# Transposes placed between the matmuls of the scores and of the values on TensorE

**Profiler page.** One profiled execution on the slowest core, in us unless ns is written; L12 is line 12 of the kernel. 1 busy time (PEld: TensorE's weight loads), 2 busy tenths in 40 slices (PEclk: granted clock), 3 DMA queues, 4 the chain that ended last, 5 costly groups with the idle time before them and its releaser, 6 DMA issues.

```text
span 854.6 us, 13061 instructions
## 1 busy us (share of the span) xinstructions
PE 822.7 (96%) x4656; PEld 768.9 (90%) x4656; DVE 527.5 (62%) x766; ACT 386.6 (45%) x673; POOL 311.6 (36%) x188
## 2 busy tenths in 40 slices
PE   4899999999998999999999999999999999999998
PEld 3788889889887999999988989999999999899896
DVE  2889999999998578780044434347878303443433
ACT  2687887887887343432222222234344222222222
POOL 3323433432411445454432323234545533232231
PEclk8799999999999999999999999999999999999999
DMA  9935635635520021212122122142121222221212
GB/s 212 204 83 126 148 82 119 148 84 116 112 57 1 25 71 52 68 37 74 56 75 74 52 71 68 42 148 74 49 74 37 62 61 74 74 65 57 74 37 75
DMA packets 99667, 68.76 MB, mean 80 GB/s; under 512 B 31921, under 2 KB 87729, under 8 KB 99633
## 3 DMA queue, kind: packets, MB, share of 16 engines
q1 hardware_dynamic: 97824, 67.34, 29.9%
q10 hardware_dynamic: 1808, 0.98, 0.5%
HBM read 45.10 MB, written 3.15 MB: 56 GB/s over the span
## 4 chain that ended last, share of the span: by engine, by line
PE 85%; ACT 9%; DVE 3%; DMA 1%; issue 1%; SPq 0%
PE psum L1024 22%; PE psum L1026 22%; PE psum L1025 22%; PE psum L902 8%; PE psum L977 5%; ACT prob L535 4%; ACT pt_hi L509 4%; PE psum L953 2%; PE psum L956 2%; DVE negmax L687 1%; DVE pt_lo L680 1%; DMA kb<-bits 1%; DMA raw_k<-k 1%; DVE o_sum L726 0%; PE psum L925 0%
## 5 line engine op out<-in xcount | busy, mean ns | idle before, releaser
L458 POOL TENSOR_TENSOR w_lo<-w_raw,w_hi 128x1024 fp32r<-128x1024 f32 x74 | 177.4, 2398 | 270.1 <-ACT w_hi L559 270.1
L1024 PE MATMUL psum<-x_hi,w_hi 128*128 128x384 f32 x640 | 214.7, 335 | 1.7 <-DVE gf L850 1.7
L1026 PE MATMUL psum<-x_hi,w_lo 128*128 128x384 f32 x640 | 214.2, 335 | 0.0
L1025 PE MATMUL psum<-x_lo,w_hi 128*128 128x384 f32 x640 | 214.0, 334 | 0.0
L559 ACT ACTIVATE w_hi<-w_raw 128x1024 fp32r<-128x1024 f32 x74 | 78.4, 1060 | 173.2 <-PE psum L1026 173.1
L821 DVE RECIPROCAL expg<-expg 128x768 f32<-128x768 f32 x24 | 118.9, 4953 | 40.0 <-ACT expg L599 40.0
L1024 PEld LDWEIGHTS psum<-x_hi,w_hi 128*128 128x128 f32 x640 | 120.1, 188 | 4.4 <-issue 2.3
L1025 PEld LDWEIGHTS psum<-x_lo,w_hi 128*128 128x128 f32 x640 | 120.2, 188 | 1.3
L1026 PEld LDWEIGHTS psum<-x_hi,w_lo 128*128 128x128 f32 x640 | 120.1, 188 | 0.0
L680 DVE TENSOR_TENSOR pt_lo<-psum,pt_hi 128x384 fp32r<-128x384 f32 x192 | 98.0, 552 | 16.6 <-ACT pt_hi L509 15.5
L848 DVE TENSOR_SCALAR neg<-psum,alpha_c 128x384 f32<-128x384 f32 x64 | 39.3, 614 | 103.6 <-PE psum L1026 103.6
(11 more groups left out here) (93 smaller groups left out, 1230.9 us busy)
## 6 DMA issues: line engine op xcount, KB each, us to landing
w_raw<-moe_w_in SPq DMA_DIRECT2D x30, 256.0 KB, 2.8
w_raw<-moe_w_out SPq DMA_DIRECT2D x30, 256.0 KB, 2.9
w_raw<-moe_w_gate SPq DMA_DIRECT2D x24, 256.0 KB, 3.0
w_raw<-moe_w_val SPq DMA_DIRECT2D x24, 256.0 KB, 3.3
w_raw<-moe_w_out SPq DMA_DIRECT2D x32, 192.0 KB, 2.6
ka<-tk_hi SPq DMA_DIRECT2D x30, 192.0 KB
raw_k<-k SPq DMA_DIRECT2D x16, 192.0 KB, 3.3
raw_v<-v SPq DMA_DIRECT2D x8, 384.0 KB, 3.4
```

Source lines behind the costliest of these rows:

```text
L458: nc.gpsimd.tensor_tensor(w_lo[:, slot, :], w_raw[:, slot, :], w_hi[:, slot, :].bitcast(fp32), ALU.subtract).then_inc(wlo_ok, 1)
L1024: nc.tensor.matmul(dst, ah, bh, start=first and n == 0, stop=False)
L1025: nc.tensor.matmul(dst, ah, bl, start=False, stop=False)
L1026: ins = nc.tensor.matmul(dst, al, bh, start=False, stop=last and n == len(pairs) - 1)
```

**Timings so far.**

- median of 3 runs: 855.34 us (855.26 to 856.02)
- the profiled execution: 856.38 us, span 854.6 us
- granted TensorE clock, mean: 0.991 of full speed
- TensorE matmul busy (PE): 822.7 us (96%)
- TensorE weight load busy (PEld): 768.9 us (90%)
- VectorE (DVE): 527.5 us (62%)
- ScalarE (ACT): 386.6 us (45%)
- GpSimd (POOL): 311.6 us (36%)
- chain of waits that ended last: PE 85%, ACT 9%, DVE 3%, DMA 1%

**Task.**

```python
def _attn_ref(q, k, v, proj):          # q, k, v: (2, 8, 768, 64), proj: (64, 6)
    scale = 1.0 / np.sqrt(D)
    q_bits = (np.einsum('bhsd,dk->bhsk', q, proj) > 0).astype(np.int64)
    k_bits = (np.einsum('bhsd,dk->bhsk', k, proj) > 0).astype(np.int64)
    powers = 2 ** np.arange(n_bits)
    q_bucket = np.sum(q_bits * powers, axis=-1)
    k_bucket = np.sum(k_bits * powers, axis=-1)
    mask = q_bucket[:, :, :, None] == k_bucket[:, :, None, :]
    scores = scale * np.matmul(q, k.transpose(0, 1, 3, 2))
    scores = np.where(mask, scores, -1000000000.0)
    attn = np.exp(scores - np.max(scores, axis=-1, keepdims=True))
    attn = attn / (np.sum(attn, axis=-1, keepdims=True) + 1e-09)
    return np.matmul(attn, v)

def _moe_ref(x, w_gate, w_val, w_out):        # x: (1536, 512), d_ff 1536
    g = x @ w_gate
    return (g * (1.0 / (1.0 + np.exp(-g))) * (x @ w_val)) @ w_out

def _moe2_ref(x, w_in, w_out, alpha):         # d_ff 2048
    h = x @ w_in
    return (np.maximum(h, 0.0) + alpha * np.minimum(h, 0.0)) @ w_out

# reference: _moe2_ref(_moe_ref(tokens of _attn_ref))
```

**Modification.** The functions that issue transposes, scores, values and the further units become generators that yield after each instruction (a projection after its six). `run` exhausts one; `between` issues one instruction of the second after each of the first, and then what is left of the second. For each tile the upper three transposes of `prob` are issued as before; the lower three alternate with the first score matmuls (transpose, score, transpose, score, transpose, score, score). A further unit of q, k or the inverses alternates with the four matmuls of the values (value, transpose, value, transpose, value, transpose, value); projections stay behind the values. The waits for the PSUM banks of both units of `prob` now stand ahead of the upper transposes. The matmuls and transposes themselves, and the other engines' programs, are the same.

```diff
--- before.py
+++ after.py
@@ -898,9 +898,12 @@
                 return psum[:, bank(unit), :]
 
             def transposes(u, tiles):
+
                 for n, tile in enumerate(tiles):
                     ins = nc.tensor.transpose(u[:, n * P:n * P + P], tile, ident[:, :])
-                ins.then_inc(ring_full, 1)
+                    if n == len(tiles) - 1:
+                        ins.then_inc(ring_full, 1)
+                    yield
 
             def turned(unit):
 
@@ -908,7 +911,7 @@
                 raw, landed = (raw_q, q_in) if kind == "q" else (raw_k, k_in)
                 pe.wait_ge(landed, 32 * p + 32)
                 u = open_unit(unit)
-                transposes(u, [raw[:, t].rearrange("p h d -> p (h d)") for t in range(3 * hf, 3 * hf + 3)])
+                yield from transposes(u, [raw[:, t].rearrange("p h d -> p (h d)") for t in range(3 * hf, 3 * hf + 3)])
 
             def projections(unit):
 
@@ -938,7 +942,7 @@
 
                 pe.wait_ge(wide_ok, p + 1)
                 u = open_unit(unit)
-                transposes(u, [r_wide[:, t].rearrange("p h d -> p (h d)") for t in range(3 * hf, 3 * hf + 3)])
+                yield from transposes(u, [r_wide[:, t].rearrange("p h d -> p (h d)") for t in range(3 * hf, 3 * hf + 3)])
 
             def scores(g):
                 hd, t = divmod(g, NT)
@@ -952,10 +956,13 @@
                 for hf in range(2):
                     nc.tensor.matmul(psum[:, s0 + hf, 0:HALF], qa[:, slot, t_cols(t)], ka[:, slot, half(hf)],
                                      start=True, stop=False)
+                    yield
                 for hf in range(2):
                     ins = nc.tensor.matmul(psum[:, s0 + hf, 0:HALF], qb[0:76, slot, t_cols(t)],
                                            kb[0:76, slot, half(hf)], start=False, stop=True)
-                ins.then_inc(scored, 1)
+                    if hf == 1:
+                        ins.then_inc(scored, 1)
+                    yield
 
             def values(n, third):
 
@@ -977,16 +984,27 @@
                         ins = nc.tensor.matmul(psum[:, OUT_BANK, 0:HALF], vs[:, hd // 2 % 2, hd % 2, kt, :],
                                                part[:, n % 2, kt, :], start=kt == 0 and part is pt_hi,
                                                stop=kt == NT - 1 and part is pt_lo)
-                if third == 2:
-                    ins.then_inc(av_ok, 1)
+                        if kt == NT - 1 and part is pt_lo:
+                            ins.then_inc(av_ok, 1)
+                        yield
 
             def other_unit(unit):
                 if unit[0] in ("q", "k"):
-                    turned(unit)
+                    yield from turned(unit)
                 elif unit[0] == "b":
-                    projections(unit)
+                    yield from projections(unit)
                 else:
-                    spread_inverse(unit)
+                    yield from spread_inverse(unit)
+
+            def run(work):
+                for _ in work:
+                    pass
+
+            def between(work, others):
+
+                for _ in work:
+                    next(others, None)
+                run(others)
 
 
             pe.wait_ge(ident_ok, 1)
@@ -998,25 +1016,28 @@
                                               raw[:, 3 * hf + m].rearrange("p h d -> p (h d)"), ident[:, :])
                 ins.then_inc(first_full, 1)
             for unit in FIRST_UNITS:
-                other_unit(unit)
-            scores(0)
-            scores(1)
+                run(other_unit(unit))
+            run(scores(0))
+            run(scores(1))
             for g in range(TILES):
 
                 pe.wait_ge(exp_ok, g + 1)
-                for hf in range(2):
-                    u = open_unit(("P", g, hf))
-                    transposes(u, [prob[:, g % 2, t_cols(n)] for n in range(3 * hf, 3 * hf + 3)])
-                if g + 2 < TILES:
-                    scores(g + 2)
-                if g >= GROUP:
-                    values(g // GROUP - 1, g % GROUP)
-                for unit in extras(g):
-                    other_unit(unit)
+                upper, lower = (transposes(open_unit(("P", g, hf)),
+                                           [prob[:, g % 2, t_cols(n)] for n in range(3 * hf, 3 * hf + 3)])
+                                for hf in range(2))
+                run(upper)
+                between(lower, scores(g + 2) if g + 2 < TILES else iter(()))
+                others = [values(g // GROUP - 1, g % GROUP)] if g >= GROUP else []
+                others += [other_unit(unit) for unit in extras(g)]
+                if len(others) == 2 and extras(g)[0][0] != "b":
+                    between(*others)
+                else:
+                    for work in others:
+                        run(work)
             for third in range(3):
-                values(GROUPS - 1, third)
+                run(values(GROUPS - 1, third))
             for unit in LAST_UNITS:
-                other_unit(unit)
+                run(other_unit(unit))
 
             def product(dst, pairs, first, last):
 
```

**Effect.** Change in run time: +2.5%.

The kernel takes 877.54 us (median of 4 runs, 877.27 to 877.59) against 855.68 us for the kernel before: the ratio is 1.0251, with a 95% interval of 1.0238 to 1.0265. It is slower by 22 us, just above the range of the prediction, which forecast a loss of 12 us. The granted TensorE clock was 0.994 of full speed in the profiled execution, against 0.991 before: the slower kernel had the higher clock.

What follows compares the result with a forecast made beforehand. The prediction took a ring across TensorE and ScalarE, not a nearly full TensorE, to set the attention tile's period. A loss of 14 us, less 2 returned, made plus 12: 867.5 us, range 859 to 877.

Steps and rivals of the forecast that it cites:

- A ring across TensorE and ScalarE: Attention stage: transposes of `prob`, two `pt_hi` copies, next exponential and next transposes set the tile's period, 2.47 us.
- a slack of 0.07 us: In the ring: the second `pt_hi` copy could begin 0.89 us after the first transpose, but was put at about 0.96.
- Two scores ahead cost 0.30 us less the slack: Ahead of the sixth transpose: two score loads, 0.30 us less 0.07, lengthen the ring by some 0.2 us, allowing for hidden loads.
- Nine of twelve tiles pay: Attention stage: about 9 of 12 tiles, 72 of 96, pay 0.2 us each, 14 us.
- Cheaper alternation returns 2 us: In the few tiles where ScalarE waits for TensorE, the delay hides and alternation may return some 2 us over the stage.
- The strongest case for faster: Alternation hides 0.05 of each transpose's 0.11 us; 24 tiles TensorE holds regain 0.3 us each, 7 us: 848 us; chance 0.10.
- The alternation of the values costs nothing: Attention stage: the values, interleaved with further units, end no later in sum.

**Why the prediction was right in its direction and wrong in its size.**

The main cause of the measured loss: two score matmuls now run ahead of the sixth transpose of each tile and put it back by 0.36 us. ScalarE copies the second half of the transposes before it computes the next exponential, and TensorE's next transposes wait for that exponential. The delay therefore enters every round of this ring, and its period, the time from one tile's exponential to the next, went from 2.48 to 2.79 us in eight of twelve tiles. With the alternation of the scores alone the kernel took 877.45 us against 855.2 before, all of the loss; with that of the values alone 853.98 us.

**A ring across TensorE and ScalarE, not TensorE's own work, sets the period: right.** TensorE was busy for 96% of the span before, but its order of work, not its amount, decided. In the kernel before, a tile took 2.48 us both with a further unit of three transposes, where the weight loads waited 0.17 us for the exponential, and without one, where they waited 0.53 us: TensorE was nearly as slow as the ring in half of the tiles, but did not set the pace. From the first transpose's load to the first load of the values took 1.23 us in the kernel before (157.37 to 158.60) and 1.24 us in a tile after (156.53 to 157.77), for the same six transposes and four scores. TensorE's matmul time hardly changed (825.7 us against 822.7) and the attention stage became 21 us longer.

**The second copy, and with it the exponential, needs the sixth transpose, with a slack of 0.07 us: right, and about 0.05 measured.** That the slack came out so near is in part luck, by two errors that nearly cancel: the sixth transpose began 0.60 us after the first and not 0.53, and a copy began 0.31 us after the last transpose it reads and not 0.36. With one score ahead of the sixth transpose the kernel took 862.41 us and the period was 2.61 us, 0.13 more than before; with two ahead it was 0.31 more. The first increment is smaller by the slack.

**Two scores ahead cost 0.30 us less the slack, "some 0.2 us allowing for hidden loads": here the prediction failed.** Two things went wrong in this term. The price of two scores was read from their weight loads, which stand 0.30 us long in one row because the two loads, 0.19 us each, overlap; by the matmul records, the sixth transpose went from 0.60 to 0.96 us behind the first, 0.36 us or 0.18 per score. And the allowance for hidden loads, which took 0.23 us down to 0.2, had no row behind it: a transpose and a score in alternation take 0.29 us (loads at 157.05 and 157.34), about the 0.11 of a transpose and the 0.18 of a score in sum. Nothing was hidden that had not been hidden before. The ring grew by 0.31 us where 0.2 was forecast. The Trainium skill, "TensorE: Matmul & The Clock Gate", section "Step-by-step: what each phase is for" of Part 2, says that only weight loads are pulled ahead, and that "MATMULs themselves stay in program order". The trace agrees: the sixth transpose's load begins at 157.34 us, during the second score's matmul (157.23, 0.42 us long), and its own matmul begins at 157.49, after those of both scores.

**Nine of twelve tiles pay: close.** Of twelve tiles, eight pay 0.31 us, one behind the transposes of the inverses 0.23, the two behind projections, which TensorE holds, 0.01 to 0.02, and one that had taken 2.84 us came down to 2.79. The sum is 2.65 us for twelve tiles, and 21.6 us were measured over all 96. The forecast counted 72 tiles; at 0.31 instead of 0.2 us they give 22 us.

**Cheaper alternation returns 2 us in the tiles where ScalarE waits for TensorE: wrong.** The two of twelve that TensorE holds did not become shorter (3.11 to 3.12 and 3.13 us): it is the same false allowance as above. Two others did become shorter with the values alternating alone, and that kernel gained 1.2 us; but they were as short, at 2.61 us, in the kernel with one score ahead, where the values do not alternate, so cheaper alternation is not shown to be the cause.

**The strongest case for faster, that alternation hides half of each transpose: it did not occur.** A pair of a transpose and a score takes the sum of its parts, 0.29 us. Nor does switching cost anything: with two scores as a block ahead of the lower transposes, and no alternation at all, the kernel took 877.17 us, as much as with it.

**The alternation of the values costs nothing: right.** Alone it gave 853.98 us against 855.2, a ratio of 0.9982 (0.9972 to 0.9992). The small gain lies in two tiles of twelve, whose values began sooner behind the exponential; why they did stays open.

**What to carry to other kernels.**

Before moving work on an engine that looks full, find the ring that sets the period and ask which single instruction of that engine it needs; what is set ahead of that instruction is paid in every round, beyond the slack. Here one score matmul cost 0.13 us a round and a second 0.18, so the block that another engine waits for belongs first, and independent work behind it. Price the delay by the start of the matmul that is waited for, not by weight loads, which run ahead.

**What the runs showed of the hardware.**

Alternating 128x128 transposes with 384-column matmuls changed TensorE's throughput neither way: 0.29 us for a pair, against about 0.11 and 0.18 us in runs of their own kind. A transpose took 0.27 us from start to modelled end while six in a row took 0.87 us, so its own duration says little of its cost in a run. Where ScalarE was free, the copy that reads a bank began 0.31 us after the start of the last transpose into it.
